# Who waits for an output scatter's landing, and when the router's logits may start, in an attention and expert kernel

**Trace summary.** How to read it: one execution, slowest core, us unless ns; L and a number is a source line. 1 busy time by engine, 2 the same in 40 slices (tenths; PEclk the granted TensorE clock), 3 DMA queues, 4 the chain that set the end, 5 groups by cost and what they waited for, 6 DMA issues and landing times. The chain is left out here.

```text
span 528.5 us, 13344 instructions
## 1 busy us (share of the span) xinstructions
PE 509.0 (96%) x5386; PEld 431.4 (82%) x5386; DVE 304.2 (58%) x492; ACT 262.1 (50%) x450; POOL 220.2 (42%) x224
## 2 busy tenths in 40 slices
PE   6998999999999999999998999999999999999993
PEld 5897999999999998678886777888887777888872
DVE  5686878889887654386515657522375568522231
ACT  3565676676785331553625556322555557422330
POOL 3079999999999950437610011001101102100001
PEclk9999999999999999999999999999999999999998
DMA  8465474655500000007579398211382876111101
GB/s 290 143 226 189 138 233 149 211 182 151 190 32 1 1 1 0 1 1 241 219 249 340 107 338 317 89 40 40 101 296 53 346 287 257 41 40 41 54 24 44
DMA packets 31351, 75.34 MB, mean 143 GB/s; under 512 B 4159, under 2 KB 4415, under 8 KB 31296
## 3 DMA queue, kind: packets, MB, share of 16 engines
q1 hardware_dynamic: 25600, 60.37, 33.9%
q0 software_dynamic: 3104, 9.46, 4.6%
q10 hardware_dynamic: 2592, 4.74, 3.1%
HBM read 57.46 MB, written 17.55 MB: 142 GB/s over the span
## 5 line engine op out<-in xcount | busy, mean ns | idle before, releaser
L568 POOL TENSOR_TENSOR gate<-gate,tap 128x576 f32<-128x576 f32 x64 | 93.2, 1456 | 5.3
L612 POOL DMA_INDIRECT out_rows<-o_sb,meta_cur x18 | 18.6, 1034 | 151.9 <-DVE o_sb L1450 151.9
L1437 DVE TENSOR_TENSOR h_t<-pair_ps,h_t 128x512 fp32r<-128x512 f32 x36 | 24.9, 690 | 88.4 <-ACT h_t L1177 88.4
L662 PE MATMUL turn<-wts,h_t 128*128 128x512 f32 x144 | 60.0, 417 | 0.7 <-issue 0.7
L662 PE MATMUL num_ps<-wts,y_t 128*128 128x512 f32 x144 | 59.5, 413 | 1.1 <-PEq L999 1.1
L663 PE MATMUL turn<-wts,h_t 128*128 128x512 f32 x144 | 57.0, 396 | 0.0
L663 PE MATMUL num_ps<-wts,y_t 128*128 128x512 f32 x144 | 56.9, 395 | 0.0
L664 PE MATMUL turn<-wts,h_t 128*128 128x512 f32 x144 | 56.8, 395 | 0.0
L664 PE MATMUL num_ps<-wts,y_t 128*128 128x512 f32 x144 | 56.8, 395 | 0.0
L1211 DVE TENSOR_REDUCE absmax<-pair_ps 128x8 f32<-128x1024 f32 x31 | 38.0, 1225 | 28.9 <-PE pair_ps L671 28.8
L1169 ACT ACTIVATE h_sb<-num_ps 128x512 f32<-128x512 f32 x36 | 21.6, 599 | 65.7 <-PE num_ps L664 65.7
(11 more groups left out here) (212 smaller groups left out, 1119.6 us busy)
## 6 DMA issues: line engine op xcount, KB each, us to landing
ring<-in_w SPq DMA_DIRECT2D x36, 512.0 KB, 7.1
stage<-in_w SPq DMA_DIRECT2D x28, 512.0 KB
kq_t<-in_kq SPq DMA_DIRECT2D x15, 576.0 KB, 6.2
sorted_rows<-padrow SPq DMA_DIRECT2D x9, 771.0 KB, 5.7
v_sb<-in_v_aug SPq DMA_DIRECT2D x16, 325.0 KB, 3.3
ysl<-sorted_rows ACTq DMA_DIRECT2D x18, 257.0 KB
wout_t<-in_w_out_t SPq DMA_DIRECT2D x1, 1024.0 KB, 8.7
wval_sb<-in_w_val SPq DMA_DIRECT2D x1, 1024.0 KB, 10.1
```

Source lines behind the costliest of these rows:

```text
L568: nc.gpsimd.tensor_tensor(g, g, tap[:, t % 2, :], ALU.add).then_inc(conv_step, 1)
L662: nc.tensor.matmul(dst, x[0], w[0], start=first, stop=False)
L1437: V.tensor_tensor(parts[1], proj_ps[half][:], parts[0].bitcast(F32), ALU.subtract).then_inc(ht_ok, 1)
```

**Starting point.**

| what | number |
|---|---|
| time, median of 3 runs | 530.26 us (529.9 to 531.05) |
| span of the profiled execution | 528.5 us |
| TensorE busy | 509.0 us, 96% |
| VectorE, ScalarE, GpSimd busy | 304.2, 262.1, 220.2 us |
| granted TensorE clock | 9 tenths or more in 39 of 40 slices, 8 in the last |
| copies of `meta_cur` in line 1440 | 18, from 279.9 to 516.3 us |
| output scatters of line 612 | 18, from 286.4 to 521.7 us, 983 to 1116 ns each on GpSimd |
| their time from issue to landing, min / median / max | 2.7 / 2.7 / 8.4 us |
| scatters of remnants in line 606 | 7, 1194 ns each |
| chain that ended last | TensorE 14%, ScalarE 1%, others 0% |

**Task.**

```python
def _moe_ref(x, w_val, conv_w, w_out):
    ...
    gate = 1.0 / (1.0 + np.exp(-gate_pre))       # gate_pre: causal convolution with 5 taps
    val = x @ w_val
    return (gate * val @ w_out).astype(np.float32)

def _moe2_ref(x, w_gate, w_local, w1, w2):       # B, S, D, E, F = 4, 576, 512, 8, 1024
    logits = np.einsum('bsd,de->bse', x, w_gate)
    local_gate = 1.0 / (1.0 + np.exp(-np.einsum('bsd,de->bse', x, w_local).squeeze(-1)))
    ...
            fresh_e = int(np.argmax(logits[b, s]))
            if s == 0 or local_gate[b, s] < 0.5:
                e = fresh_e
            else:
                e = prev_e if prev_e >= 0 else fresh_e
    ...
            h = np.maximum(x[b, s] @ w1[e], 0.0)
            out[b, s] = p[e] * (h @ w2[e])
```

**Modification.** VectorE waits for the landing of the scatter before itself (`out_done`), and GpSimd waits for nothing after it has issued a scatter; `o_free` is gone. TensorE's one wait for all gate products ahead of the logits becomes four, one ahead of each channel group of the first piece.

```diff
@@ gpsimd
-            pool.sem_inc(o_free, 1)
             first = 0
             for e in range(E):
...
                                                  oob_is_err=False).then_inc(out_done, 16)
-                    pool.wait_ge(out_done, t * 16 + 16)
-                    pool.sem_inc(o_free, 1)
                 first = last
@@ tensor
-            pe.wait_ge(gated_ok, B * 2 * CT)
-
-
             for bank, at in lg_pieces:
                 w = at.stop - at.start
                 for c in range(CT):
+                    if at.start == 0:
+                        pe.wait_ge(gated_ok, (B - 1) * 2 * CT + 2 * (c + 1))
                     for j in range(LG):
                         ins = nc.tensor.matmul(bank[j * LGW:(j + 1) * LGW, 0:w], wog[:, c, :],
@@ vector
                 dve.wait_ge(yt_copy, t + 1)
-                dve.wait_ge(o_free, t + 1)
+                if not isinstance(t, int) or t >= 1:
+                    dve.wait_ge(out_done, t * 16)
                 V.tensor_copy(meta_cur[:], meta_next[:]).then_inc(meta_ok, 1)
```

More of the change, by code:

```diff
@@ L289, in attention_moe_kernel @@
         out_done = sem("out_done")
-        o_free = sem("o_free")
         passed = sem("passed")
```

**Outcome.** The edit saved 0.52% of the run time.

The changed kernel takes 528.22 us, the median of 6 runs (526.85 to 528.81), beside 530.87 us for the kernel before in 6 runs (529.9 to 533.06). The ratio is 0.9948, 95% interval 0.9931 to 0.9965: it is faster by 2.7 us at the medians, 1.9 to 3.7 us by the interval.

What follows compares the result with a forecast made beforehand. TensorE, busy 96% of the span, was taken to bound the kernel. 530.26 - 0.5 (logits) - 0.15 (end) = 529.6 us, a gain of 0.12%, range 528.8 to 530.3 us.

Steps and rivals of the forecast that it cites:

- 0.5 at the logits: Before the first logits matmul: four group waits remove TensorE's whole 0.55 us idle time, of which 0.5 us is kept.
- GpSimd's loop exit: At the kernel's end: it now falls under the last scatter's landing, estimated at 0 to 0.3 us, 0.15 in the sum.
- GpSimd's first remainder: After the logits: one of four in 4.99 us from 210.90, there by 212.2, before the first output product at about 214.9.
- the handshake of each tile: Scatter in the tile loop: VectorE waited 2.7 us in 2 of 18 tiles; the shorter signal path is worth nothing.
- a slack of 3.8 us: Expert tile: the remainder of y ends at 501.12, TensorE first reads it at 504.95, so no TensorE wait follows.
- The way to slower: Remnant scatter beside the tile's scatter: landing some 4 us longer, slack used up, about 531.5 us; slower by over 0.2%: 0.08.

**Why the prediction was wrong.**

The forecast was a gain of 0.65 us, 0.5 at the logits and 0.15 at the end; measured were 2.7 us. The traces place 2.2 us of it, 1.6 at the end and 0.6 at the logits; some 0.5 us stay open.

**The main cause, the end of the kernel, was mis-sized tenfold.** The prediction said that the last scatter and its landing stay, and that only GpSimd's loop exit falls under the landing, "0 to 0.3 us". No row gave that range, and the loop exit was the wrong thing to price: from the last release at 524.5 to the drain at 524.7 it was 0.2 us. What stands behind it on GpSimd is the kernel's closing drain (the instruction with which an engine ends), which took 3.59 us in the profile before and started at 524.7, only once the last scatter had landed. Without GpSimd's wait it is issued at 521.1 and ends 3.60 us behind the scatter's own instruction, at 525.8. Behind the scatter's start it ends 2.0 us sooner, and 0.4 us of this go again between GpSimd's last two closing semaphores, for a reason that no row shows. From the last scatter's start to the end of the span 6.8 us became 5.2 us, a gain of 1.6 us. With the scatter's waits alone changed the kernel took 528.88 us (ratio 0.9964) and had the same 5.2 us; with one wait for the last landing put back at the very end of GpSimd's program, everything else as after the change, it took 530.16 us (ratio 0.998 against 0.9948 for the change), and the stretch was 7.2 us.

The failed step, then, is the overlap at the end: what the landing hides was taken to be the loop exit alone. The last scatter starts at 521.7 us and lands 2.7 us later, at 524.4 us, in a span of 528.5 us. For the remaining 4.1 us the prediction has no term, neither which engine spends them nor what lets it begin. The view of line 216, the closing instructions, has the answer in one row of the kernel before: `POOLq DRAIN`, 3587 ns, from 524.7. SyncE, which also waits for the landing, drains in 7 ns, so that its wait was harmless and GpSimd's wasn't.

**The logits were right in mechanism and near in size.** Forecast 0.5 us, found 0.62 us between the last value matmul and the first output product, 6.13 us before and 5.51 us after. The first three channel groups had their gate products, the fourth had it by the time TensorE came to it, and GpSimd's first remainder was there in time. With this part alone the kernel took 530.34 us, ratio 0.9983.

**In the profiled executions the handshake of each tile was worth nothing, but not for the reason given.** The prediction gave no gain to VectorE's waiting for the landing itself instead of for GpSimd's release. From the first output product to the last scatter the kernels took 306.27 us before and 306.28 us after, and 306.28 us with the scatter's waits alone changed. The prediction rested on a slack of 3.8 us between the remainder of y and its reader, taken from a tile near 500 us, in which VectorE hadn't waited for a landing at all. In the two tiles in which it had, around 329 and 392 us, the slack was 0.4 and 0.5 us. The profiled executions with GpSimd's wait gone had their longest landings at 7.8 to 8.7 us, and TensorE's matmuls never waited for y; at 8.7 us, with the scatter's waits alone changed, a weight load did, for 0.2 us. In the execution with only the logits changed, and so with the old handshake, a landing took 9.4 us and TensorE fell 1.3 us behind in the two tiles.

Whether the direct wait is worth something in most executions isn't shown, but the timed runs hint at it. The stretches add up to 2.2 us for the whole change, 1.6 us for the scatter's waits alone and 0.2 us for the kernel with one wait put back at the end; the medians give 2.7, 2.1 and 0.8 us. All three have the direct wait and some 0.5 us more than their stretches, and for the third 0.2 us lies below the interval of 0.5 to 1.7 us. For the logits alone, with the old handshake on both sides, the stretch and the medians agree (0.62 and 0.66 us). In the two tiles that wait, the copy came 8.4 to 9.6 us behind the scatter's start in the two profiled executions with the old handshake and 7.4 to 8.8 us in the four with the direct wait. Six executions are too few to say that this is no chance: they differ by up to 1.6 us (208.41 to 210.05) already at the last value matmul, ahead of the change.

**The way to slower didn't come.** Remnant scatters do go out beside the tile's scatter now, at 383.05 us instead of 392.05 us in one expert, but the longest landing was 7.8 us, against 8.4 us before, and 8.7 us with the scatter's waits alone changed; the prediction feared some 4 us more.

**What to carry to other kernels.**

Read what each engine does behind the last real instruction, and which engine's closing drain ends last: in this kernel GpSimd's wait for the last landing was paid first and the drain of 3.6 us behind it. Let an engine whose drain is cheap (SyncE, 7 ns here, which awaits it in the kernel after) await the last landing, and let GpSimd run out as early as its work allows. And take slack from the very tile in which the wait occurs: the tiles of one loop had 0.4 and 3.8 us.

**What the runs showed of the hardware that wasn't expected.**

GpSimd's closing drain took 3.59 us behind an awaited landing in the kernel before, 3.73 us when that wait was put back at the end of the kernel after, 3.72 us when a memset of 0.10 us followed the wait, and in the kernel after it ended 3.60 us behind the end of a running scatter's instruction. SyncE's and ScalarE's took 7 and 8 ns, and GpSimd's own drain at the start of the kernel 0.19 us. The Trainium skill, "VectorE: DVE Perf Modes", section "The DRAIN you can't avoid", gives about 12 ns on all five engines for the drains that the runtime puts around a kernel. Whether the rows here, which carry lines of kernel.py, are of that kind the trace doesn't tell; SyncE's and ScalarE's are as short, GpSimd's isn't. What GpSimd does in these 3.6 us no run here shows. In the kernel after, its drain ends at 525.8 us, 1.8 us behind the landing as SyncE saw it (524.0 us) and later than every other drain, so GpSimd still sets the end but for the last 0.6 us; a version in which another engine has the last work wasn't tried.
